# Attention into two feed-forward layers on one core: a1T and half of packedT copied by ScalarE, w_out centred row by row, second scores ahead of the weights' turns, column sums last

**Profile.** One profiled execution on the slowest core, in us unless ns is written; L12 is line 12 of the kernel. 1 busy time (PEld: TensorE's weight loads), 2 busy tenths in 40 slices (PEclk: granted clock), 3 DMA queues, 4 the chain that ended last, 5 costly groups with the idle time before them and its releaser, 6 DMA issues.

```text
span 1034.0 us, 14973 instructions
## 1 busy us (share of the span) xinstructions
PE 1001.0 (97%) x6050; PEld 806.9 (78%) x6050; DVE 609.7 (59%) x984; ACT 348.4 (34%) x559; POOL 269.0 (26%) x228
## 2 busy tenths in 40 slices
PE   7997789999999999999999999999999999999998
PEld 5655458788888888887888888888888888888887
DVE  2888889856665678556466636656355725553021
ACT  4766544433433424324122332214122331223111
POOL 0368652957947585600000000000000000000000
PEclk9999999999999999999999999999999999999999
DMA  8988734346443363215754435543546345442351
GB/s 283 387 276 293 260 129 169 102 165 219 171 165 144 140 231 123 82 63 208 289 210 165 185 121 195 214 170 126 182 184 214 146 159 182 175 153 92 112 163 41
DMA packets 47269, 183.17 MB, mean 177 GB/s; under 512 B 8160, under 2 KB 8160, under 8 KB 37600
## 3 DMA queue, kind: packets, MB, share of 16 engines
q1 hardware_dynamic: 40976, 147.21, 40.2%
q0 software_dynamic: 6224, 35.00, 8.9%
HBM read 134.62 MB, written 47.58 MB: 176 GB/s over the span
## 4 chain that ended last, share of the span: by engine, by line
PE 81%; DVE 11%; ACT 4%; issue 3%; POOL 1%; DMA 0%; ACTq 0%; DVEq 0%
PE ps L1133 28%; PE ps L766 26%; PE ps L1165 14%; PE ps L1156 5%; PE ps L1035 2%; PE ps L875 1%; ACT a L1237 1%; DVE h_lo L1525 1%; DVE spot L1847 1%; DVE bn L1714 1%; DVE packedT L1585 1%; PE ps L780 1%; DVE spot L1838 1%; DVE a2T L1620 1%; POOL a L668 1%
## 5 line engine op out<-in xcount | busy, mean ns | idle before, releaser
L1133 PE MATMUL ps<-ys,slot 128*128 128x512 f32 x1512 | 346.1, 390 | 0.6
L1133 PEld LDWEIGHTS ps<-ys,slot 128*128 128x128 f32 x1512 | 283.2, 188 | 62.8 <-ACT spot L1208 3.9
L1838 DVE TENSOR_TENSOR spot<-ps,spot 128x512 f32<-128x512 f32 x108 | 74.3, 688 | 104.6 <-PE ps L1133 75.4
L1208 ACT ACTIVATE spot<-ps 128x512 f32<-128x512 f32 x90 | 52.8, 596 | 208.1 <-PE ps L1133 197.1
L766 PE MATMUL ps<-ln_lo,w_out_s_hi 128*128 128x512 f32 x280 | 109.0, 389 | 0.0
L766 PE MATMUL ps<-ln_hi,w_out_s_lo 128*128 128x512 f32 x280 | 109.0, 389 | 0.0
L766 PE MATMUL ps<-ln_hi,w_out_s_hi 128*128 128x512 f32 x280 | 108.9, 389 | 0.0
L1165 PE MATMUL ps<-w_out_s_lo,h_hi 128*128 128x512 f32 x216 | 84.0, 389 | 0.0
L1165 PE MATMUL ps<-w_out_s_hi,h_hi 128*128 128x512 f32 x216 | 84.0, 389 | 0.0
L1165 PE MATMUL ps<-w_out_s_hi,h_lo 128*128 128x512 f32 x216 | 84.0, 389 | 0.0
L1341 ACT ACTIVATE u<-ps,neg_max 128x1024 f32<-128x1024 f32 x36 | 40.2, 1118 | 126.0 <-DVE neg_max L1696 126.0
(11 more groups left out here) (158 smaller groups left out, 1488.5 us busy)
## 6 DMA issues: line engine op xcount, KB each, us to landing
slot<-w_operands SPq DMA_DIRECT2D x36, 1792.0 KB, 7.2
w_operands<-stage POOLq DMA_DIRECT2D x18, 1024.0 KB, 4.9
v_raw<-in_v_dram SPq DMA_DIRECT2D x8, 1152.0 KB, 6.3
q_raw<-in_q_dram SPq DMA_DIRECT2D x32, 288.0 KB, 5.1
y_features<-yst SPq DMA_DIRECT2D x9, 1024.0 KB, 4.4
y_raw<-y_features SPq DMA_DIRECT2D x9, 1024.0 KB, 5.3
out_dram<-spot SPq DMA_DIRECT2D x36, 256.0 KB, 2.1
slot<-w_operands SPq DMA_DIRECT2D x9, 1024.0 KB, 5.1
```

The source lines that it names most:

```text
L1133: last = pe.matmul(ps[:, group_bank(g, k), :], w[:, a - 1, i, kk, :], ys[:, b, j, kk, :], start=n < 4 and kk == 0 and e == 0, stop=kk == K ...
L1208: return act.activation(dst, src, ACT.Copy)
L1838: dve.tensor_tensor(dst[:, :], a, b, op).then_inc(ready, 1)
```

**Old kernel.**

| what | value |
|---|---|
| median of 3 runs | 1035.26 us (1034.15 to 1037.35) |
| the profiled execution's own time | 1035.78 us |
| its span | 1034.0 us |
| PE busy | 1001.0 us (97%) |
| PEld (weight loads) busy | 806.9 us (78%) |
| DVE busy | 609.7 us (59%) |
| ACT busy | 348.4 us (34%) |
| POOL busy | 269.0 us (26%) |
| chain that ended last | PE 81%; DVE 11%; ACT 4%; issue 3%; POOL 1% |
| PE busy of 18.00 us, 97 to 115 us | 14.68 us |
| DVE busy of the same 18.00 us | 16.01 us |
| PE busy of 96.00 us, 204 to 300 us | 96.00 us |

**Task.**

```python
def sm_attn(qq, kk, vv):
    s = scale * qq @ kk.T
    a = exp(s - max(s)); a = a / (sum(a) + 1e-9)
    return a @ vv
p_packed = sm_attn(p, k, v)             # 32 packed rows a head
out = sm_attn(q, p_packed, p_packed)
x = out as (4608 tokens, 512)
h = x @ w_in                            # 512 -> 1024
solu = h * softmax(h)
ln = (solu - mean) / sqrt(var + 1e-6) * g_ln
x = ln @ w_out                          # 1024 -> 512
h2 = maximum(maximum(x @ w1, x @ w2), x @ w3)   # 512 -> 768
result = h2 @ w_out2                    # 768 -> 512
```

**Modification.**

- a1T's middle part of four blocks is copied by ScalarE, as the two other parts are; before, VectorE did it.
- packedT is copied half by VectorE and half by ScalarE, with a semaphore of its own for the second half.
- The centring of w_out takes one row block at an early place and the other at a later place of steps 3 to 5; the last two row blocks move from step 6 into the last step, and GpSimd's split of them into high and low stands there together, ahead of the last scaling.
- On TensorE the second half of the second scores, scores2(b, 1), stands ahead of the turning of a1 and of the fourth turn of k (in the step of the means, ahead of the same turn).
- The column sums come at the end of step 2 instead of in its middle; the means come ahead of the third turn of k in step 3.
- ScalarE runs exp2(b, 0) ahead of the copy of k's last part.

```diff
@@ order of the turned banks
-            names += [("k", b + 2, j) for j in range(QH)]
-            if b == MEAN_STEP:
-                names += [("column",)]
+            names += [("k", b + 2, j) for j in range(2)]
             if b == MEAN_STEP + 1:
                 names += [("mean",)]
-            names += [("k", b + 2, QH), ("p", b + 2)]
+            names += [("k", b + 2, j) for j in range(2, QH + 1)] + [("p", b + 2)]
...
+        if b == MEAN_STEP:
+            names += [("column",)]
@@ GpSimd
-                if b > MEAN_STEP:
+                if MEAN_STEP < b < B - 2:
                     hi_w_out(b - MEAN_STEP - 1)
...
             for g in range(QUADS):
                 sub2(B - 1, g)
-            lo_w_out(B - MEAN_STEP - 3)
+            hi_w_out(K1 // 2 - 1)
+            lo_w_out(K1 // 2 - 1)
             for g in range(QUADS):
                 scale2(B - 1, g)
@@ TensorE
+                if turn_at["q", b, n] == turn_at["packed", b] + 2:
+
+                    pe.wait_ge(packedT_second, b + 1)
...
-                pe.wait_ge(a1T_first, 2 * b + 2)
-                pe.wait_ge(a1T_second, b + 1)
+                pe.wait_ge(a1T_copied, 3 * b + 3)
@@ TensorE, step (scores2 and merge also wait for packedT_second, b + 1)
                     scores2(b, 0)
                 if third and not first:
                     up(0, 0)
+                if b == MEAN_STEP + 1:
+                    column_means()
                 if first:
                     turn_k(b + 2, 2)
+                if b == MEAN_STEP + 1:
+                    scores2(b, 1)
+                if first:
                     turn_k(b + 2, 3)
-                if b == MEAN_STEP:
-                    column_sums()
-                if b == MEAN_STEP + 1:
-                    column_means()
+                if third and first and b != MEAN_STEP + 1:
+                    scores2(b, 1)
                 if second:
                     turn_a1(b + 1)
-                if third:
+                if third and not first:
                     scores2(b, 1)
...
                     scores1(b + 2, 0)
                     scores1(b + 2, 1)
+                if b == MEAN_STEP:
+                    column_sums()
@@ ScalarE
-                n = 4 if part == 0 else 1
+                n = 4 if part < 2 else 1
...
+            def copy_packedT(b):
+
+                act.wait_ge(packedT_filled, b + 1)
+                src = turned("packed", b)[:, 0:QUADS * P].rearrange("c (y l n) -> c l y n", l=2, n=NPACK)
+                dst = packedT[b % 2][:, :, :].rearrange("c (y l) n -> c l y n", l=2)
+                for jj in range(2):
+                    last = copy(dst[half(jj), 1], src[half(1), 1])
+                last.then_inc(packedT_second, 1)
@@ ScalarE, step
                 if second:
                     exp1(b + 1, 0)
                     exp1(b + 1, 1)
+                if b == MEAN_STEP + 1:
+                    copy_mean()
                 if first:
                     copy_k(b + 2, 2)
                     copy_k(b + 2, 3)
                 if second:
-                    copy_a1(b + 1, 0)
-                    copy_a1(b + 1, 2)
-                if b == MEAN_STEP:
-                    copy_columns()
-                if b == MEAN_STEP + 1:
-                    copy_mean()
+                    for part in range(3):
+                        copy_a1(b + 1, part)
                 if third and not first:
                     exp_h(0, 0)
-                if first:
-                    copy_k(b + 2, QH)
                 if third:
                     exp2(b, 0)
                 if first:
+                    copy_k(b + 2, QH)
                     copy_p(b + 2)
...
                 if third:
                     exp2(b, 1)
                 if second:
+                    copy_packedT(b + 1)
                     copy_q(b + 1, 2)
...
                 if third and b < 2:
                     hi_a(b)
+                if b == MEAN_STEP:
+                    copy_columns()
@@ VectorE
-                for l in range(2):
-                    for jj in range(2):
-                        last = dve.tensor_copy(dst[half(jj), l], src[half(l), l])
+                for jj in range(2):
+                    last = dve.tensor_copy(dst[half(jj), 0], src[half(0), 0])
                 last.then_inc(turn_copied[turn_bank("packed", b)], 1)
@@ VectorE, step
                 if third:
                     max2(b, 0)
-                if second:
-                    copy_a1(b + 1)
...
                 if MEAN_STEP < b < B - 2:
-                    centre(b - MEAN_STEP - 1)
+                    centre(b - MEAN_STEP - 1, 2 * (b - MEAN_STEP - 1))
...
                 if third and not first:
-                    centre(b - MEAN_STEP - 1)
                     max_h(0, 1)
...
                 if second and not first:
                     copy_q(b + 1, QH)
+                if MEAN_STEP < b < B - 2:
+                    centre(b - MEAN_STEP - 1, 2 * (b - MEAN_STEP - 1) + 1)
                 if third:
                     turn_out(b, 1)
@@ VectorE, last_step
                 max2(b, 0)
                 max2(b, 1)
+                centre(K1 // 2 - 1, K1 - 2, K1 - 1)
                 inverse2(b, 0)
```

More of the change, by code:

```diff
@@ L230, in packed_attention_ffn @@
     kT_filled, pT_filled, qT_filled, packedT_filled = sem("kT_filled"), sem("pT_filled"), sem("qT_filled"), sem("packedT_filled")
+    packedT_second = sem("packedT_second")
     s1_filled, m1_ready, nb1_ready, s1_exp = sem("s1_filled"), sem("m1_ready"), sem("nb1_ready"), sem("s1_exp")
     inv1_step, inv1_ready = sem("inv1_step"), sem("inv1_ready")
-    a1T_filled, a1T_first, a1T_second = sem("a1T_filled"), sem("a1T_first"), sem("a1T_second")
+    a1T_filled, a1T_copied = sem("a1T_filled"), sem("a1T_copied")
     u_filled = sem("u_filled")
@@ L1242, in copy_a1 @@
                 act.wait_ge(a1T_filled, 3 * b + part + 1)
-                n = 4 if part == 0 else 1
+                n = 4 if part < 2 else 1
                 copy(a1T[:, 4 * part:4 * part + n, :], ps[:, a1T_banks[part], 0:n * P].rearrange("r (j c) -> r j c", j=n))\
-                    .then_inc(a1T_first, 1)
+                    .then_inc(a1T_copied, 1)
             def copy_q(b, n):
@@ L1525, in lo, with centre @@
                 return dve.tensor_tensor(dst, src, hi.bitcast(F32), ALU.subtract)
-            def centre(n):
-                if n == 0:
+            def centre(n, *rows):
+                if rows[0] == 0:
                     dve.wait_ge(*turn_done("mean"))
                     dve.wait_ge(m_low[0], 2)
-                elif n >= 2:
+                elif n >= 2 and rows[0] == 2 * n:
                     dve.wait_ge(w_out_split, n - 1)
-                for c in (2 * n, 2 * n + 1):
+                for c in rows:
                     dve.scalar_tensor_tensor(weight_raw[n % 2][:, c % 2 * DM:(c % 2 + 1) * DM], w_out_raw[:, c, :],
@@ L1552, in inverse1 @@
                 dve.reciprocal(inv1[:, :], sum1_eps[:, :]).then_inc(inv1_ready, 1)
[L1554 to L1558, removed]
             def turned(*name):
```

**Predicted.** The prediction took TensorE to bound the kernel's end and a chain with VectorE fullest to bound the attention stage. Gains of 4.7 + 0.5 + 1.5 + 2.3 = 9.0 us, less 1 us for new waits, gave 1027 us, range 1021 to 1032.5.

**After the run.** Run time stayed within half a per cent, down by 0.49%.

| | before | changed |
|---|---|---|
| median | 1035.32 us (1034.15 to 1037.35) | 1030.92 us (1029.21 to 1032.11) |
| span of the profiled execution | 1034.0 us | 1029.3 us |
| DVE busy | 609.7 us | 598.8 us |
| ACT busy | 348.4 us | 355.9 us |
| start of packedT's copy, step -1 | 23.16 us | 23.36 us |

The ratio is 0.9951 with a 95% interval of 0.9939 to 0.9964: faster by half a per cent, 4.4 us. The gain stands at 4.3 us where the first product with w_out starts; behind that point the two spans are 863.9 and 863.5 us long.

The account below looks back on a forecast made before the run.

Parts of the forecast that it names:

- The step that TensorE's late part is full: Behind the attention stage TensorE is busy almost without a gap; a microsecond saved before about 200 us should arrive at the end.
- The step that VectorE's relief is worth 4.7 us: Attention stage: copies moved to ScalarE and a filled wait save 4.7 us in steps 3 to 5, 0.5 us in five others.
- The step on the column sums of w_out and their means: Steps 2 and 3: moving the sums (1.92 us) gains 1.0 us, moving the means (1.13 us) gains 0.5 us.
- The step on the last two row blocks of w_out: Step 6: both centring rows leave the chain for a 2.63 us idle gap in the last step, gaining 2.3 us.
- The reserve of 1 us for new waits: Whole change: 1 us taken off the summed gain for waits from new orders, GpSimd's w_out split before the last scaling included.
- The rival that the prediction named: All eight steps: ScalarE's a1T copies and the third k turn behind the scores delay packing by 1.5 us, giving 1038 us.

**Why the prediction had the direction right and the gain nearly twice too large.**

The prediction was 1027 us, faster; the kernel takes 1030.9 us. The gain is 4.4 us where 8.3 us were forecast.

**The main cause of the gain is that ScalarE makes copies that VectorE made.** With these copies alone (a1T's middle part of 0.68 us and two of packedT's four pieces, 1.20 us to 0.58 us) the kernel took 1030.9 us against 1035.6 us before. VectorE was the fullest engine of the stage (busy 16.01 of 18.00 us in one stretch), and its share of the chain that ended last fell from 11% to 8% with the copies alone. The rest of the change adds up to about nothing: the new centring of w_out alone won 2.8 us and the new orders alone lost 3.1 us. The changed kernel without the copies was not run.

**The step that TensorE's late part is full, so that a gain of the attention stage arrives at the end, held.** The lead was 4.3 us at the first product with w_out and 4.7 us in the spans.

**The step that VectorE's relief is worth 4.7 us in the three steps that centre w_out, and 0.5 us in the five others, came near in its total and missed in its split.** It counted 0.6 and 0.68 us of copies and 0.29 us of a filled wait in each step that centres. Steps 4 and 5 now take 15.83 and 15.59 us and not 17.33 and 17.06: 1.5 us each, as predicted, but partly by luck. With the copies alone they took 16.74 and 16.09 us, so the copies give 0.6 and 1.0 us where 1.28 us were counted, and the rest is the centring's and the orders'. Outside these three steps the copies alone won 2.4 us, most of it in and behind step 6, and not 0.5 us. ScalarE did not run its half of packedT side by side with VectorE's either: it started 0.55 us later, behind its exp of the second scores.

**The step on the column sums of w_out and their means, a gain of 1.5 us, failed, and it is the largest miss.** The prediction said that the sums of 1.92 us, which stood alone in the chain in the middle of step 2, would cost only half of it at the end of the step, and that the means, moved earlier in step 3, would give 0.5 us. The change also puts the second half of the second scores ahead of the turning of a1, and these scores wait for VectorE's transpose of the first half. In step 2 VectorE is late with it, since it first makes the low part of a (2.89 us). TensorE stood still for 2.21 us, and a1, the softmax weights, was turned at 62.89 us, as late as with the sums in the way (62.95 us). Behind this wait TensorE's granted clock fell to 0.50 and was below 1.00 from 63 to 67 us, and the turning of a1 took 1.79 us and not 1.20, the packing 2.59 us and not 2.19. The sums were then paid in full at the end of the step, in the chain, with 1.90 us and a copy of 0.61 us. With the sums put back in the middle the kernel took 1028.8 us; with the scores put back behind the turning of a1 in that one step, 1028.6 us; so the two orders together cost about 2 us. In both of these kernels' traces the clock stayed at 1.00 in step 2. A kernel with both orders undone in step 2 was not run. The means still stood in the chain with 1.05 us (1.13 us before), and what their move gives alone was not measured. The intervals of these two ratios to the kernel before (0.9904 to 0.9946) overlap that of the changed kernel (0.9939 to 0.9964), but the traces show the lead directly, 2.4 and 2.1 us at packedT of step 3, and 1.9 and 1.8 us at the first product with w_out. All orders alone, on the kernel before, made it slower: 1038.9 us against 1035.7.

**The step on the last two row blocks of w_out, whose centring was to leave step 6 and fill an idle gap at no cost (2.3 us), failed too.** It read an idle gap of 2.63 us on VectorE in the last step and put 2.33 us of work into it. With the pair put back into step 6 the kernel took 1030.8 us, and the changed one 1030.9 us. The move made step 6 shorter by 1.7 us and the way behind it longer by 1.8 us. The gap had been set by TensorE and ScalarE, which were late in the kernel before: from 148 to 152 us TensorE ran at a granted clock of 0.53 to 0.62, behind a wait of 2.08 us, and eight transposes took 1.97 us that now take 1.09 us. In the changed kernel they run at 1.00, the gap would have been 1.35 us, and the two rows last 2.78 us.

**The reserve of 1 us for new waits was too small,** since it named GpSimd's split of w_out, and the wait that cost most was TensorE's for VectorE. The range held the result. The rival that the prediction named, the packing held back by 1.5 us in all eight steps by ScalarE's a1T copies and the orders of TensorE, occurred only in small: the a1T copies cost TensorE waits of 0.2 to 0.3 us a step, 1.8 us together in seven steps, the copies alone still gave 4.7 us, and of the eight steps only two, steps 1 and 2, became longer, by 0.4 and 0.7 us.

Added up: moving the column sums, with the early scores beside them, cost about 2 us where 1.0 us of gain was counted, and the last pair gave 0 and not 2.3 us. With these two the predicted sum of 9.0 us, ahead of its reserve, becomes 9.0 - 3.0 - 2.3 = 3.7 us, against 4.4 us measured, which is as near as medians that are uncertain by 1 to 2 us allow.

What stays open: how much of the 2 us is the clock's and how much the wait's, as no kernel had the one without the other; how the gain of the copies divides between a1T and packedT; and what the early scores alone bring over all steps. In step 1, where no sums are moved, they are likely to cost: with the orders alone TensorE waited 1.40 us for VectorE ahead of them, and the step took 16.21 us against 15.30 us before.

**What to carry to other kernels.**

When work is moved to another place of an engine's program, look for the wait that it was hiding: the engine may stop there all the same for the next operand, and the moved work is paid in full at its new place. An operation moved ahead in one engine's order brings its own wait with it, so read for each step when the engine that releases it is done, not only in a typical step but in those with extra work. An idle gap is set by other engines; before filling it, ask whether the same change makes them earlier.

**What the runs showed of the hardware that was not expected.**

The granted clock fell to 0.50 in the middle of the attention stage behind a single wait of TensorE: of 2.21 us in step 2 of the changed kernel and of the same kernel with the last pair of w_out put back, and of 2.73 us with the new orders alone. It did not fall in step 2 behind waits of 1.00 us (kernel before) or 0.55 us (second scores late in step 2). It isn't the wait's length alone: behind one wait of 2.08 us in step 6 the clock fell to between 0.53 and 0.62 in the kernel before and stayed at 1.00 in the kernel with the new orders alone, and it stayed at 1.00 behind 2.06 us with the last pair put back. In the same place it fell behind 1.8 us with the column sums back in the middle of step 2 and 1.9 us with the second scores late in step 2, and stayed at 1.00 behind 1.8 us in the changed kernel and 1.9 us with the copies alone. What decides is not shown.

VectorE's tiny operation on 128x2 elements takes 0.16 us in step 1, and 2.02 us when GpSimd makes the low part of w_out at the same time. Timeline of the changed kernel, steps 1 and 6:

```profile
44.73 0.16 DVE L1570 TENSOR_SCALAR sum_eps<-sum 128x2 f32<-128x2 f32 x1
...
127.22 2.40 POOL L653 TENSOR_TENSOR w_out_s_lo<-weight_raw,w_out_s_hi 128x1024 fp32r<-128x1024 f32 x1
...
127.63 2.02 DVE L1570 TENSOR_SCALAR sum_eps<-sum 128x2 f32<-128x2 f32 x1 [0.19 <-ACT a L1248]
```

It ends at 129.65 us, 0.03 us behind GpSimd's operation. In the kernel before, the same operation took 1.58 us, stood in the chain that ended last, and also ended 0.03 us behind GpSimd's (132.69 and 132.66 us). With the last pair of w_out put back, one on 128x18 elements took 1.93 us and ended 0.03 us behind GpSimd's as well (150.21 and 150.18 us). The Trainium skill, page "SBUF — State Buffer", section "SBUF: two separate sides", says that the two engines share a pair of ports which one of them locks for its whole instruction while the other is blocked; the trace agrees, as the small operation ends with the large one and isn't slowed in proportion. Not every operation of GpSimd holds it up: beside one with a single input, of 3.88 us from 60.11 us on, the small operation at 61.99 us took 0.29 us.
